# Expert logits of the first batch on VectorE, and logit columns beside the last two heads' values

### What is the reference?

```python
# 1. attention: B=2, H=8, S=768, D=64; a query sees the keys of its own cluster (16 of them)
scores = np.where(q_assign[..., :, None] == k_assign[..., None, :], scale * q @ k.T, -1e9)
attn = softmax(scores)                      # all keys equal when the cluster has no key: the mean of v
x = (attn @ v) -> [1536 tokens, 512]        # 8 heads x 64 columns
# 2. mixture of experts: E=8, F=1024, one expert per token
xn = x / (norm(x) + 1e-6);  en = expert_emb / (norm(expert_emb) + 1e-6)
logits = xn @ en.T / tau
expert_idx = argmax(logits, axis=1)
gate_w = softmax(logits)[expert_idx]
x[mask_e] = gate_w * (relu(x[mask_e] @ w1[e]) @ w2[e])      # for each expert e
# 3. (x @ w_a) * (x @ w_b) @ w_out, inner width 1536
```

### What does the change do?

The first batch's 48 logit columns (six tiles by eight experts) are made on VectorE: `scalar_tensor_tensor` multiplies a token tile of `x_tok` (128x512) by an embedding that was copied to all partitions, and sums along the row. Four stand in each of rounds 8 to 13, fifteen in round 14, nine in round 15. The embeddings go out to DRAM in round 3 and come back to 128 partitions in round 5. The first batch's tiles are no longer turned; the second's six are, in rounds 14 and 15, at every second place. For heads 14 and 15 the values get eight more columns, the values' product with the embeddings' part of that head: their values are loaded again, turned and projected in round 13, so that `times_v` and the mean bring these heads' part of the logits along. The block of turns after the last head is gone, and the last head's result is taken out behind the picking of the experts.

```diff
-VW = D + 2
+VW = D + E + 2
+DC = D + E
         def early_tile(r, place):
-            return [NT * (r - HEADS + 2) + place] if HEADS - 2 <= r < HEADS else []
+            return [NT // 2 * (r - HEADS + 2) + place // 2] if HEADS - 2 <= r < HEADS and place % 2 else []
+        def batch_logits(r, place):
+            if H <= r < HEADS - 2:
+                return [4 * (r - H) + place] if place < 4 else []
+            if r == HEADS - 2:
+                return [24 + 3 * place + i for i in range(3)] if place < 5 else []
+            return [39 + 2 * place + i for i in range(2) if 39 + 2 * place + i < NT * E] if r == HEADS - 1 else []
...
+            def by_tokens(r, place):                       # VectorE
+                for i in batch_logits(r, place):
+                    j, e = i // E, i % E
+                    if i == 0:
+                        dve.wait_ge(x_done, H)
+                        dve.wait_ge(en_in, 16 * (E // 2))
+                    else:
+                        dve.wait_ge(lg_made, i)
+                    dve.scalar_tensor_tensor(lg_junk[:], x_tok[:, j, :], 1.0, en_all[:, e, :], ALU.mult, ALU.mult,
+                                                    accum_out=lg_all[:, j, e:e + 1]).then_inc(lg_made, 1)
...
-                for n in masked(r): find_keys(n)
+                for n in masked(r):
+                    by_tokens(r, 0)
+                    find_keys(n)
                 sum_v(r)
-                for n in masked(r): row_max(n, 0)
+                for n in masked(r):
+                    by_tokens(r, 1)
+                    row_max(n, 0)
                 if r == HEADS - 2: low_chunk(0, 0, 0)
                 for place in range(NT):
                     for t in early_tile(r, place): keep_turned(t)
+                    if r >= HEADS - 2: by_tokens(r, place)
                 for n in made(r): unit0_odd(n, 1)
                 for n in masked(r):
                     row_max(n, 1)
+                    by_tokens(r, 2)
                     row_max(n, 2)
                 for n in made(r): unit0_odd(n, 3)
-                for n in masked(r): row_max(n, 3)
+                for n in masked(r):
+                    by_tokens(r, 3)
+                    row_max(n, 3)
...
+                if r == HEADS - 1:
+                    dve.wait_ge(fill_lg_ready, 2)
+                    link(dve.tensor_tensor(lg_two[:], lg_two[:], fill_lg[1][:], ALU.add))
+                    dve.wait_ge(lg_done, NT)
+                    dve.wait_ge(lg_made, NT * E)
+                    link(dve.tensor_tensor(lg_all[:, NT:TT, :], lg_ps[:, NT:TT, :], lg_two[:], ALU.add))
                 token_major(r)
-            dve.wait_ge(xt_full, TT + 2)
-            dve.wait_ge(lg_done, TT)
-            dve.tensor_copy(x_t[1][:, 0:3, :], x_turned[1][:, 0:3 * P].rearrange("p (j t) -> p j t", j=3)
-                            ).then_inc(xt_last_dve, 1)
+            link(dve.tensor_tensor(lg_head[:], o_tiles[:, :, D:DC], weight[:, :, None].to_broadcast([P, NT, E]), ALU.mult))
+            link(dve.tensor_tensor(lg_all[:, NT:TT, :], lg_all[:, NT:TT, :], lg_head[:], ALU.add))
...
             dve.tensor_tensor(pick[:], desc8, by_expert(first), ALU.is_equal).then_inc(pick_ready, 1)
+            take_output(HEADS - 1)
...
+            def turn_values(i):                            # TensorE
+                if i == 0:
+                    for h in range(2):
+                        pe.transpose(t0[:, 3 * P + h * E:3 * P + (h + 1) * E], emb_two[:, h, :, :].rearrange("e a d -> e (a d)"),
+                                     cst[0:E, C_ID:C_ID + E])
+                for a in range(3):
+                    last = pe.transpose(t0[:, a * P:(a + 1) * P], q_raw[i][:, 2 * a * D:2 * (a + 1) * D], ident)
+                last.then_inc(ve_full, 1)
+            def project_values(i):
+                for a in range(3):
+                    at = 3 * P + 2 * E + 2 * E * a
+                    last = pe.matmul(t0[:, at:at + 2 * E], x_t[i][:, a, :], en_two[:, i, :], start=True, stop=True,
+                                     skip_group_check=True)
+                last.then_inc(ve_full, 1)
...
-            logits(TT - 1)
-            pe.wait_ge(x_done, HEADS)
-            pe.wait_ge(xt_taken, TT)
-            for half in range(2):
-                for i in range(3):
-                    last = pe.transpose(x_turned[half][:, i * P:(i + 1) * P], x_tok[:, NT + 3 * half + i, DM - P:DM], ident)
-                last.then_inc(xt_full, 1)
-            for half in range(2):
...
-                for i in range(3):
-                    j = NT + 3 * half + i
-                    last = pe.matmul(pair[:, 1, j * E:(j + 1) * E], x_t[half][:, i, :], en_t[:, KD - 1, :],
-                                     start=False, stop=True, skip_group_check=True)
-            last.then_inc(lg_full, 1)
```

More of the change, by code:

```diff
@@ L142, in build @@
         gate = sb("gate", [P, TT], F32)
+        lg_all = sb("lg_all", [P, TT, E], F32)
         ssq = sb("ssq", [P, TT], F32)
@@ L161, in build @@
             x_t = [sb(f"x_t{i}", [P, KD, P], F32, ctx) for i in range(2)]
+            en_all = sb("en_all", [P, E, DM], F32, ctx)
+            lg_junk = sb("lg_junk", [P, DM], F32, ctx)
         with ExitStack() as ctx:
@@ L224, in build @@
         cent = sba("cent", [P, D], F32)
-        emb = sba("emb", [E, DM], F32)
-        junk = sba("junk", [P, DM], F32)
+        emb, junk = g_sb[0:E, :], a_sb
         nrm = sba("nrm", [P, 16], F32)
@@ L247, in build @@
         weight = sba("weight", [P, NT], F32)
-        v_sum = [sba(f"v_sum{i}", [P, D], F32) for i in range(2)]
-        v_mean = [sba(f"v_mean{i}", [P, D], F32) for i in range(2)]
+        v_sum = [sba(f"v_sum{i}", [P, DC], F32) for i in range(2)]
+        v_mean = [sba(f"v_mean{i}", [P, DC], F32) for i in range(2)]
+        emb_two = sba("emb_two", [E, 2, 2, D], F32)
+        en_two = sba("en_two", [P, 2, 2 * E], F32)
+        fill_lg = [sba(f"fill_lg{i}", [P, NT, E], F32) for i in range(2)]
+        lg_head = sba("lg_head", [P, NT, E], F32)
+        lg_two = sba("lg_two", [P, NT, E], F32)
         v_fill = sba("v_fill", [P, NT, D], F32)
@@ L291, in build @@
         xt_full, xt_taken = sem("xt_full"), sem("xt_taken")
-        xt_last_act, xt_last_dve = sem("xt_last_act"), sem("xt_last_dve")
+        emb_ready = sem("emb_ready")
+        values_in = sem("values_in")
+        ve_full, ve_free = sem("ve_full"), sem("ve_free")
+        fill_lg_ready = sem("fill_lg_ready")
         ssq_done, root_done, exp_sum = sem("ssq_done"), sem("root_done"), sem("exp_sum")
-        lg_done, lg_full, lg_shifted = sem("lg_done"), sem("lg_full"), sem("lg_shifted")
+        lg_done, lg_shifted = sem("lg_done"), sem("lg_shifted")
         pick_ready, rank_full, ranks_kept = sem("pick_ready"), sem("rank_full"), sem("ranks_kept")
@@ L314, in build @@
         out_stored = [sem("out_stored0"), sem("out_stored1")]
+        emb_out, en_in, lg_made = sem("emb_out"), sem("en_in"), sem("lg_made")
+        emb_rows = nc.dram_tensor("emb_rows", [1, E * DM], F32, kind="Internal").ap()
         x_rows = nc.dram_tensor("x_rows", [T, DM], F32, kind="Internal").ap()
@@ L383, in early_tile @@
         def early_tile(r, place):
-            return [NT * (r - HEADS + 2) + place] if HEADS - 2 <= r < HEADS else []
-        def early_parts(j):
-            return KD if j < NT else KD - 1
+            return [NT // 2 * (r - HEADS + 2) + place // 2] if HEADS - 2 <= r < HEADS and place % 2 else []
[5 more added lines that the diff above has]
+            return [39 + 2 * place + i for i in range(2) if 39 + 2 * place + i < NT * E] if r == HEADS - 1 else []
         rounds = range(-1, HEADS + 1)
@@ L397, in valid @@
             return 0 <= n < HEADS
+        LAST = HEADS - 2
         block = whole.enter_context(nc.Block())
@@ L492, in _ @@
                     load_v(r + 3)
+                if r == LAST - 2:
+                    sp.wait_ge(lo_ready, 2 * HEADS)
+                    for i in range(2):
+                        sp.dma_start(q_raw[i][:], v_heads[LAST + i]).then_inc(values_in, 16)
                 for n in masked(r):
@@ L504, in _ @@
                     sp.dma_start(late[:], consts[:, C_LATE:C_W]).then_inc(late_in, 16)
+                if r == 3:
+                    sp.wait_ge(setup_dve, 3)
+                    sp.dma_start(emb_rows.rearrange("o (e d) -> (o e) d", e=E), emb[:]).then_inc(emb_out, 16)
+                if r == 5:
+                    sp.wait_ge(emb_out, 16)
+                    for i in range(E // 2):
+                        sp.dma_start(en_all[:, 2 * i:2 * i + 2, :].rearrange("p e d -> p (e d)"),
+                                     emb_rows[:, 2 * DM * i:2 * DM * (i + 1)].to_broadcast([P, 2 * DM])).then_inc(en_in, 16)
                 if H + 1 <= r <= H + NT:
@@ L515, in _ @@
             sp.wait_ge(lo_ready, 2 * HEADS)
+            sp.wait_ge(ve_full, 4)
             load_expert(0, 0, 0, (1, 2, 3))
@@ L585, in make_fill @@
                     pool.wait_ge(x_done, n)
```

(139 more changed lines are left out.)

### Where does the old version spend its time?

How to read it: one execution, slowest core, us unless ns; L and a number is a source line. 1 busy time by engine, 2 the same in 40 slices (tenths; PEclk the granted TensorE clock), 3 DMA queues, 4 the chain that set the end, 5 groups by cost and what they waited for, 6 DMA issues and landing times.

```text
span 856.8 us, 13231 instructions
## 1 busy us (share of the span) xinstructions
PE 815.2 (95%) x5451; PEld 739.1 (86%) x5451; DVE 423.0 (49%) x696; ACT 285.3 (33%) x497; POOL 120.7 (14%) x111
## 2 busy tenths in 40 slices
PE   5989999999999999579999999999999999999996
PEld 4779999999999999469999999988888888888885
DVE  6667776667777652567555555634213111221111
ACT  3212333333233343445555555533213111211111
POOL 1002211112221010113333330000001000010001
PEclk9989999999999999679999999999999999999998
DMA  4312222222222243077777667530001000010001
GB/s 122 82 44 70 68 57 52 61 59 54 66 72 50 56 145 114 18 242 221 214 200 215 200 199 238 181 124 1 1 0 50 1 1 0 1 50 1 0 1 49
DMA packets 58239, 72.37 MB, mean 84 GB/s; under 512 B 17800, under 2 KB 40192, under 8 KB 58176
## 3 DMA queue, kind: packets, MB, share of 16 engines
q1 hardware_dynamic: 54944, 63.71, 25.6%
q0 software_dynamic: 2784, 7.58, 2.9%
q10 hardware_dynamic: 448, 0.19, 0.1%
HBM read 57.24 MB, written 6.30 MB: 74 GB/s over the span
## 4 chain that ended last, share of the span: by engine, by line
PE 90%; DVE 4%; DMA 2%; issue 2%; POOL 1%; ACT 0%; SPq 0%; POOLq 0%; ACTq 0%; DVEq 0%
PE bank L1394 14%; PE bank L1638 8%; PE bank L1639 8%; PE bank L1640 8%; PE pair L1348 5%; PE pair L1597 3%; PE pair L1599 3%; PE pair L1598 3%; PE bank L1317 3%; PE bank L1325 2%; PE first_pair L1378 2%; PE first_pair L1380 2%; PE first_pair L1657 2%; PE first_pair L1658 2%; PE first_pair L1656 2%; PE bank L1657 2%
## 5 line engine op out<-in xcount | busy, mean ns | idle before, releaser
L1394 PE MATMUL bank<-v_sb,prob 128*128 128x104 f32 x1152 | 144.8, 276 | 0.0
L1394 PEld LDWEIGHTS bank<-v_sb,prob 128*128 128x128 f32 x1152 | 140.5, 193 | 0.2
L960 DVE TENSOR_REDUCE neg_max<-pair 128x1 f32<-128x768 f32 x93 | 88.7, 954 | 67.1 <-PE pair L1348 67.1
L1265 DVE TENSOR_TENSOR g_sb<-bank,a_sb 128x512 f32<-128x512 f32 x36 | 24.9, 691 | 187.5 <-PE bank L1640 187.5
L1638 PE MATMUL bank<-x_hi,wt 128*128 128x512 f32 x288 | 112.1, 389 | 1.7 <-issue 1.7
L1640 PE MATMUL bank<-x_hi,wt 128*128 128x512 f32 x288 | 112.1, 389 | 0.0
L1639 PE MATMUL bank<-x_lo,wt 128*128 128x512 f32 x288 | 112.0, 389 | 0.0
L682 ACT ACTIVATE prob<-first_pair 128x384 f32<-128x384 f32 x128 | 59.2, 490 | 132.4 <-PE first_pair L1380 132.4
L1027 DVE TENSOR_TENSOR wt<-w_raw,wt 128x2048 fp32r<-128x2048 f32 x41 | 93.6, 2287 | 15.7 <-ACT wt L717 15.7
L717 ACT ACTIVATE wt<-w_raw 128x2048 fp32r<-128x2048 f32 x41 | 78.2, 1909 | 0.5 <-issue 0.5
L1597 PE MATMUL pair<-ht_hi,wt 128*128 128x240 f32 x256 | 71.3, 279 | 0.0
(11 more groups left out here) (244 smaller groups left out, 1602.3 us busy)
## 6 DMA issues: line engine op xcount, KB each, us to landing
w_raw<-in_moe_w_dram SPq DMA_DIRECT2D x32, 1024.0 KB, 7.8
q_raw<-in_q_dram SPq DMA_DIRECT2D x16, 192.0 KB, 2.4
k_raw<-in_k_dram SPq DMA_DIRECT2D x16, 192.0 KB, 2.5
v_sb<-in_v_dram SPq DMA_DIRECT2D x16, 192.0 KB, 3.0
qb<-qa SPq DMA_DIRECT2D x16, 192.0 KB, 2.6
kc<-kd SPq DMA_DIRECT2D x16, 192.0 KB, 2.6
w_raw<-in_moe_w_a_dram SPq DMA_DIRECT2D x3, 1024.0 KB, 5.3
w_raw<-in_moe_w_b_dram SPq DMA_DIRECT2D x3, 1024.0 KB, 8.1
```

Of the source, the lines that this page charges most:

```text
L960: dve.tensor_reduce(neg_max[n % 2][:, t:t + 1], masked_in(n, t)[:, :, 0:HALF], AX.XY, ALU.max, negate=True).then_inc(mx_done, 1)
L1394: last = pe.matmul(o_ps[:, t * VW:t * VW + VZ], prob[s][:, j, t * P:(t + 1) * P], v_in_sb[u][:, j, :], start=(j == 0 and t == 0), stop=(j ...
```

### How fast was the old version?

| | |
|---|---|
| median of 3 runs | 856.94 us (856.62 to 857.71) |
| profiled execution | 858.68 us, span 856.8 us |
| TensorE matmul busy | 815.2 us (95%) |
| VectorE busy, whole span | 423.0 us (49%) |
| VectorE busy from 290 to 309 us (round 13) | 11.49 of 19 us |
| TensorE busy from 309 to 328 and from 328 to 347 us (rounds 14, 15) | 19.00 of 19 us each |
| VectorE busy in the same two stretches | 8.32 and 5.33 us |
| TensorE busy from 347 to 372 us | 8.98 of 25 us |
| granted TensorE clock from 347 to 372 us | 0.55 of full speed |

### What did the forecast say?

TensorE was taken to set the pace in rounds 8 to 13 and VectorE to limit round 14. Rounds 14 and 15 -4, tail -5.2, multiply-and-sums +1, values' turning +1: -7.2 us, 849.8 us, range 846.5 to 853.5.

### What happened to the run time?

Run time stayed within half a per cent, down by 0.39%.

The changed kernel takes 853.61 us (median of 14 runs, 849.58 to 855.97) against 857.33 us for the kernel before (14 runs, 854.5 to 859.85). The ratio is 0.9961, with a 95% interval of 0.9945 to 0.9976: 0.39% or 3.3 us faster. The forecast was 849.8 us and a range up to 853.5 us, so the time lies just outside it.

What follows compares the result with a forecast made beforehand.

Steps and rivals of the forecast that it cites:

- The pass behind the last head: Tail, last den to lmax: 6.31 us becomes three small steps and two of about 0.25 us, 1.1 us; 5.2 us gained.
- the later store of the last rows: Tail: the last head's values land about 2 us later relative to it, but their store ends well before the gather.
- The price of a multiply-and-sum: VectorE: about 0.75 us each, from a 128x512 instruction of 0.69 us, each also waiting for the one before.
- The rival in which the running sum makes each 1.1 us: Round 14 ends 5 us later, rounds 8 to 13 lose about 1 us each; 860 us; slower had chance 0.06.
- Rounds 8 to 13: TensorE sets the pace, VectorE busy 11.5 of 19 us; four new multiply-and-sums per round go before instructions that wait anyway.
- The four per round: Rounds 8 to 13: four new multiply-and-sums per round nearly hidden in VectorE's waits; 1 us allowed for all six rounds.
- The turning and projecting of two heads' values: Round 13: this new TensorE work adds about 1 us net.
- Round 14: VectorE limits it: from the weight subtraction's end at 313.2 us, its work ends at 328.0 us, against 329.25 before.
- TensorE would be done some 3 us sooner and wait: Round 14: TensorE, done by about 325 us, waits for VectorE, which ends at 328.0 us.
- Round 15: TensorE is full there; the round sheds three turned tiles net, 2.7 us.
- Rounds 14 and 15 together: Both rounds, with VectorE limiting round 14 and round 15 shedding tiles, give 4 us.

### Why was the prediction half right?

**Outcome and main cause.** The forecast was 849.8 us, 7.2 us faster; the change makes the kernel 0.39% (3.3 us) faster, 853.61 us against 857.33. The gain comes from behind the last head, where the way from "den" (VectorE's first step of taking out a head) to the row maximum of the logits took 6.31 us and takes 1.11; with that pass put back, unused, the kernel is at 1.0004 of before (0.9982 to 1.0026), so nothing that shows is left of the gain. It is no larger because TensorE waits 2.47 us at the start of round 15 for the take-out of head 14, and its granted clock falls from full (2.4 GHz) to half (1.2 GHz) for the next 9.9 us. With the wait filled by eleven useless matmuls the clock stayed at full, and the kernel took 848.12 us, 0.9916 of before (855.68 us then); with a wait of 2.10 us put into the kernel before, the clock fell in the same way, and that kernel became 5.1 us slower.

**The pass behind the last head: right.** A gain of 5.2 us was forecast from the trace of the kernel before, and the profiles show 6.31 - 1.11 = 5.20 us. It was right too that the later store of the last rows would not matter: from the row maximum of the logits to the first expert matmul the changed kernel takes 18.20 us, and before 18.80.

**The price of a multiply-and-sum: right.** 0.75 us were taken, from a 128x512 copy of 0.69 us; it is 0.73 from start to start. The rival in which the running sum makes each 1.1 us (860 us in all) did not come.

**Rounds 8 to 13: the multiply-and-sums cost less than allowed, turning the values more.** The four per round were to cost 1 us in six rounds. Rounds 8 to 12 took 92.67 to 93.38 us in four profiles with them and 92.79 and 94.00 us in two without, so they are hidden in the waits of VectorE. The prediction read VectorE as busy for 11.5 of 19 us in all six rounds; that is round 13's figure, and in rounds 8 to 11 it was 13.2 of 18.6 to 19.4 us, so there was less room than it thought, and still enough. The turning and projecting of two heads' values was put at about 1 us net in round 13; the round grew by 2.42 us, with 2.29 us of this work in its chain of waits. The term was too small by about 1.4 us. Both terms together were +2 us and came out as about +2, since the errors cancel: that is luck.

**Round 14: right in kind and size.** VectorE was forecast to limit it and to take out head 14 some 1.25 us earlier than before; it was 1.64 us earlier, counted from the den of head 13. From the end of the weight subtraction to the take-out 14.8 us were forecast and 14.3 measured. That TensorE would be done some 3 us sooner and wait was also said; it waited 2.47 us.

**Round 15: the step that failed.** The forecast let round 15 shed three turned tiles net, 2.7 us, and so took TensorE's rate as fixed. Its work did shrink: with the clock kept at full by the useless matmuls, round 15 took 15.13 us instead of 17.64, 2.5 us less. But in the changed kernel it took 19.84 us, 2.2 us more than before, so this term was off by 4.9 us: 4.7 us of it (19.84 - 15.13) are the half clock. Rounds 14 and 15 together were to give 4 us and took 0.6 us more. The forecast had named the wait and charged for the wait alone. The profile of the kernel before had a sign of it: behind the last head TensorE stood still for 1.82 us (347.44 to 349.27), and from 349.3 to 352.0 us, where it was busy all the time, the granted clock was 0.56. The Trainium skill, page "TensorE: Matmul & The Clock Gate", Part 1, names two states of the array's clock, 1.2 GHz when it is idle and 2.4 GHz when it is busy. The traces agree on the two levels, with 0.50 and 1.00 and means between them only in stretches with a change in them; but behind the wait the lower one held for 9.9 us of busy time. The kernel with the filled wait was 7.2 us faster than before, the very number of the forecast; its interval is 4.7 to 9.6 us, and the errors of the other terms nearly cancel, so the agreement to the tenth is luck.

**What stays open.** The half clock lasted to 10.0 us behind the wait in one profiled run of the changed kernel, and to 8.0 us behind the same wait in the kernel with the pass put back. What sets its length is not shown, nor that every run had it, since only the profiled run of each kernel shows where its clock was low. Of the other runs only the mean clock is known. Its median is 0.979 in the 14 runs of the changed kernel and 0.986 in the five with the wait filled; 9.9 us at half take 0.006 off a mean over 852 us, so this agrees. It is weak evidence: the kernel before had means from 0.967 to 0.985, and its three lowest belong to its three fastest runs, for which no cause is known.

### What carries over to other kernels?

When work moves from TensorE to an engine that TensorE waits for, price the wait twice: its own length, and the stretch at half clock that may follow, which here cost 4.9 us behind a wait of 2.5 us. Look at the granted clock behind each wait that a change makes, and either balance the other engine's work over the neighbouring rounds (moving six of fifteen instructions one round on gave 0.9905 of before) or, where that can't be done, keep TensorE busy with unused matmuls (0.9916). The two ratios lie within each other's intervals, so neither remedy is shown to be the better one.

### What did the runs show of the hardware that was not expected?

TensorE's waits of 2.10, 2.46 and 2.47 us in the midst of dense matmuls were each followed by the half clock. Busy without a break, TensorE got full speed back 9.7, 8.0 and 10.0 us after it had resumed. The clock did not always fall within the wait: in the kernel with the pass put back it was still 1.00 for 1.1 us behind it. A wait of 0.60 us was followed by 2.2 us at full speed, and there the work ended.

The length of a wait alone does not decide. Near 50 us all six profiles have a wait of 1.46 or 1.47 us for VectorE's row maximum. In the profile of the kernel before the clock was at half from about 52.7 to 59.5 us; in the five others it was 1.00 from 40 to 60 us.

VectorE's multiply-and-sum has both sources in SBUF, and it and a GpSimd instruction hold each other up. Its median is 0.68 us. The four longest last 1.33, 0.97, 0.84 and 0.83 us, and each starts while a GpSimd instruction is running. One that starts first, at 341.82 us, keeps its 0.69 us, and there the GpSimd instruction takes 1.16 us instead of 0.83. In the changed kernel's timeline, GpSimd first and then VectorE (the one of 1.33 us starts at 317.75 us):

```profile
317.70 0.83 POOL L618 TENSOR_TENSOR v_fill<-v_mean,lost 128x384 f32<-128x384 f32 x1 [6.66 <-ACT v_mean L735]
318.61 0.60 POOL L621 TENSOR_TENSOR fill_lg<-v_mean,lost 128x48 f32<-128x48 f32 x1
328.16 1.00 POOL L629 TENSOR_TENSOR x_tok<-x_tok,v_fill 128x384 f32<-128x384 f32 x1 [8.95 <-DVE x_tok L1017]
342.04 1.16 POOL L618 TENSOR_TENSOR v_fill<-v_mean,lost 128x384 f32<-128x384 f32 x1 [12.88 <-ACT v_mean L735]
```

```profile
328.87 0.84 DVE L1093 SCALAR_TENSOR_TENSOR lg_junk<-x_tok,en_all 128x512 f32<-128x512 f32 x1
...
341.82 0.69 DVE L1093 SCALAR_TENSOR_TENSOR lg_junk<-x_tok,en_all 128x512 f32<-128x512 f32 x1
```

Each of the four ends 0.54 or 0.55 us after the end of the GpSimd instruction that was running when it started (for the 1.33 us one 319.08 against 318.53, for the 0.84 us one 329.71 against 329.16), as if it had stood still until then. The one of 1.33 us adds 0.65 us to the round whose end TensorE waits for. The same pattern stands in the three other profiles of the changed design; it was seen in the traces and not tried by itself.
